# First expert layer: eight first tiles as straight code, the first of them gathered by token id

## What was changed

The eight first tiles are written out one after the other on every engine, without a loop or a branch between them. Further tiles, if any expert has them, are run ahead of them, behind one branch on the largest count (`most_of > TOK`), with weights loaded anew. Tiles are turned as 2 x 96 rows, not 128 + 64. The first tile's rows no longer come from `x_slots`: the attention result is stored to `x_dram` as it becomes ready, the token ids of expert 0's first 192 rows are made by comparing ranks with a row of numbers (`in_first`) and ten pairs of small matmuls, and two indirect gathers fetch them; the ten scatters follow on the same queue. The logits are partly summed during the last attention iteration, and routing steps are reordered. `keep_clock_wide` runs 16 matmuls instead of 80, and 8 more follow the branch. Four iotas are added to the constants. The last tile no longer turns rows for a next one.

```diff
--- before.py
+++ after.py
...
+        def any_more(eng):
+
+            eng.wait_ge(m["most_ready"], 1)
+            most = eng.value_load(most_of[0:1, 0:1], min_val=0, max_val=N)
+            return eng.If(most > TOK)
...
-            W1S, W2S = range(4), range(4, PIECES)
+            def store_x(b_, i0, i1):
+
+                rows = slice(b_ * S + START[i0], b_ * S + START[i1 - 1] + ROWS[i1 - 1])
+                sp.dma_start(x_dram[rows, :].rearrange("(i p) d -> p i d", p=ROWS[i0]),
+                             x_nat[0:ROWS[i0], b_ * NT + i0:b_ * NT + i1, 0:DM]).then_inc(m["x_stored"], 16)
+
+            sp.wait_ge(m["norm_done"], 2 * PAIR_UNITS)
+            store_x(0, 0, 1)
+            store_x(0, 1, NT)
+            W1S, W2S = (0, 1, 2, 3), (4, 5, 6, 7)
             stream(1, 1, W1S)
-            sp.wait_ge(m["route_ready"], 3)
+            for i in range(NT):
+                sp.wait_ge(m["norm_done"], 3 * PAIR_UNITS + NT + (i + 1))
+                store_x(1, i, i + 1)
+            def load_rows(row, signal):
+
+                sp.dma_start(x_rows[:, :, :], x_slots[bass.ds(row, TOK), 0:DM].rearrange("(g p) d -> p g d", p=ROWS_T)).then_inc(m[signal], 16)
+
+            sp.wait_ge(m["route_ready"], 4)
+            T = sp.alloc_register("sp_tile")
+            sp.reg_mov(T, 0)
+            with any_more(sp):
+                sp.wait_ge(m["scattered"], 16 * RT)
+                sp.wait_ge(m["slots_zeroed"], 16)
+                sp.wait_ge(m["first_loaded"], 16 * TURNS)
...
+            stream(1, 1, W2S[:2])
             sp.wait_ge(m["scattered"], 16 * RT)
             sp.wait_ge(m["slots_zeroed"], 16)
-
-            def load_rows(row):
-
-                for g, n in enumerate(TURN_ROWS):
-                    sp.dma_start(x_rows[0:n, g, :], x_slots[bass.ds(row + g * P, n), 0:DM]).then_inc(m["x_rows_loaded"], 16)
-
-            load_rows(0)
+            load_rows(expert_value(sp, off_of, 1, 0, N), "x_rows_loaded")
             sp.dma_start(pay[:, :, :], x_slots[0:N, DM:XROW].rearrange("(t p) c -> p t c", p=P)).then_inc(m["p2_loaded"], 16)
-            T = sp.alloc_register("sp_tile")
-            sp.reg_mov(T, 1)
-
-            def load_tile(row):
-
-                t = sp.snap(T, min_val=1, max_val=E1 + MAXT)
-                sp.wait_ge(m["xT_psum"], t * 2)
-                load_rows(row)
-                sp.reg_add(T, T, 1)
-
-            def offset_of(e):
-                return sp.value_load(off_of[0:1, bass.ds(e, 1)], min_val=0, max_val=N)
-
-            def expert(e, nxt, after, after2):
-
-                tiles = sp.value_load(tiles_of[0:1, bass.ds(e, 1)], min_val=1, max_val=MAXT)
-                with sp.If(tiles > 1):
-                    own = offset_of(e)
-                    load_tile(tile_start(own, 1))
-                with sp.If(tiles < 2):
-                    load_tile(offset_of(nxt))
-                stream(after[0], after[1], W2S, after[2])
-                stream(after2[0], after2[1], W1S, after2[2])
-                with sp.If(tiles > 1):
-                    with sp.Fori(2, MAXT) as j:
-                        with sp.If(j < tiles):
-                            own = offset_of(e)
-                            load_tile(tile_start(own, j))
-                    load_tile(offset_of(nxt))
-
-            with sp.Fori(0, E1 - 2) as e:
-                expert(e, e + 1, (e + 1, e + 1, False), (e + 2, e + 2, False))
-            expert(E1 - 2, E1 - 1, (E1 - 1, E1 - 1, False), (E1, 0, True))
-            expert(E1 - 1, 0, (E1, 0, True), (E1 + 1, 1, True))
+            stream(1, 1, W2S[2:])
+            stream(2, 2, W1S)
+            for e in range(1, E1):
+                if e < E1 - 1:
+                    sp.wait_ge(m["xT_psum"], (e + 1) * 2)
+                    load_rows(expert_value(sp, off_of, e + 1, 0, N), "x_rows_loaded")
+                n1, n2 = e + 1, e + 2
+                stream(n1, n1 % E1, W2S, n1 >= E1)
+                stream(n2, n2 % E1, W1S, n2 >= E1)
             stream(E1 + 1, 1, W2S, True)
...
+            pool.wait_ge(m["x_stored"], 16 * (2 + NT))
+            pool.wait_ge(m["first_id_ready"], 1)
+            for g_ in range(TURNS):
+                pool.indirect_dma_start(x_first[:, g_, :], None, x_dram[:, :],
+                                        bass.IndirectOffsetOnAxis(first_id[0:ROWS_T, g_:g_ + 1], 0)).then_inc(m["first_loaded"], 16)
...
-            with pool.Fori(0, E1 // 2) as pair:
-                e0 = pair * 2
-                for par in range(2):
-                    split_lo_last(e0 + (par + 1), 1 - par)
-
+            for e in range(E1):
+                split_lo_last(e + 1, (e + 1) % 2)
...
+            x_hi(0)
+            for e in range(E1):
+                tile(e, expert_value(act, off_of, e, 0, N), last=(e == E1 - 1), split=(e + 1, (e + 1) % 2))
...
+                if n == PAIR_UNITS:
+                    partial_logits()
+
+            def by_expert(r0, h0, h1):
+                return head_logits[:, r0:r0 + NT, h0 * E1:h1 * E1].rearrange("p r (h e) -> p r e h", h=h1 - h0)
+
+            def partial_logits():
+
+                dve.wait_ge(m["norm_done"], 3 * PAIR_UNITS + NT)
+                ve.tensor_reduce(r_["lg"][:, 0:NT, :], by_expert(0, 0, H), AX.X, ALU.add).then_inc(m["partial_logits"], 1)
+                ve.tensor_reduce(head_logits[:, NT:RT, H * E1:LOGITS], by_expert(NT, 0, H - 2), AX.X,
+                                 ALU.add).then_inc(m["partial_logits"], 1)
...
-            then(ve.tensor_reduce(r_["lg"][:, :, :], head_logits[:, :, :].rearrange("p r (h e) -> p r e h", h=H), AX.X, ALU.add))
+            dve.wait_ge(m["partial_logits"], 2)
+            then(ve.tensor_reduce(r_["lg"][:, NT:RT, :], by_expert(NT, H - 2, H + 1), AX.X, ALU.add))
 
             def over_e(ap):
                 return ap.unsqueeze(2).to_broadcast([P, RT, E1])
@@ -776,50 +859,59 @@
             lg, mx = r_["lg"][:, :, :], c_["mx"][:, :]
             then(ve.tensor_reduce(mx, lg, AX.X, ALU.max))
             then(ve.tensor_tensor(r_["eq"][:, :, :], lg, over_e(mx), ALU.is_equal))
-            then(ve.tensor_tensor(r_["sh"][:, :, :], lg, over_e(mx), ALU.subtract))
 
             then(ve.tensor_tensor(r_["val"][:, :, :], r_["eq"][:, :, :], descending[:, :, :], ALU.mult))
             then(ve.tensor_reduce(c_["mv"][:, :], r_["val"][:, :, :], AX.X, ALU.max))
             then(ve.tensor_tensor(r_["one"][:, :, :], r_["val"][:, :, :], over_e(c_["mv"][:, :]), ALU.is_equal))
-            for b_ in range(B):
-                then(ve.memset(r_["one"][64:P, b_ * NT, :], 0.0))
-            then(ve.tensor_copy(onehot[:, :, :], r_["one"][:, :, :]))
-            then(ve.tensor_reduce(e_["cnt"][:, :], r_["one"][:, :, :].rearrange("p r e -> p e r"), AX.X, ALU.add))
-            ve.tensor_copy(oh_sum[:, :], e_["cnt"][:, :]).then_inc(m["onehot_ready"], 1)
+            dve.wait_ge(m["sums_cleared"], 4 + B)
+            ve.tensor_tensor(onehot[:, :, :], r_["one"][:, :, :], valid[:, :, :], ALU.mult).then_inc(m["onehot_ready"], 1)
+            ve.tensor_tensor(r_["sh"][:, :, :], lg, over_e(mx), ALU.subtract).then_inc(m["shift_ready"], 1)
+            dve.wait_ge(m["onehot_ready"], 1)
+            then(ve.tensor_reduce(e_["cnt"][:, :], onehot[:, :, :].rearrange("p r e -> p e r"), AX.X, ALU.add))
+            ve.tensor_copy(oh_sum[:, :], e_["cnt"][:, :]).then_inc(m["counted"], 1)
+            dve.wait_ge(m["rank_ready"], 1)
+            rank = bank[2][:, 0:RT * E1].rearrange("p (r e) -> p r e", r=RT)
+            then(ve.scalar_tensor_tensor(out=first_slot[:, :], in0=rank[:, :, 0], scalar=1.0, in1=onehot[:, :, 0],
+                                         op0=ALU.add, op1=ALU.mult))
+            for r in range(RT):
+                ve.tensor_scalar(in_first[:, r, :], slot_row[:, :], first_slot[:, r:r + 1], None,
+                                 ALU.is_equal).then_inc(m["first_ready"], 1)
 
             dve.wait_ge(m["ex_done"], 1)
             then(ve.tensor_reduce(c_["sum"][:, :], r_["ex"][:, :, :], AX.X, ALU.add))
             then(ve.tensor_scalar(c_["eps"][:, :], c_["sum"][:, :], TINY, None, ALU.add))
             then(ve.reciprocal(x_nat[:, :, GATE], c_["eps"][:, :]))
-            dve.wait_ge(m["rank_ready"], 1)
-            rank = bank[2][:, 0:RT * E1].rearrange("p (r e) -> p r e", r=RT)
-            then(ve.tensor_copy(e_["all"][:, :], bank[2][:, 256:256 + E1]))
+            dve.wait_ge(m["token_psum"], 1)
+            ve.tensor_reduce(first_token[0:ROWS_T, :], half[3][0:ROWS_T, 0:2 * TURNS].rearrange("p (g v) -> p g v", v=2), AX.X,
+                             ALU.add).then_inc(m["first_step"], 1)
+            dve.wait_ge(m["first_step"], 1)
+            ve.tensor_copy(first_id[0:ROWS_T, :], first_token[0:ROWS_T, :]).then_inc(m["first_id_ready"], 1)
+            dve.wait_ge(m["count_ready"], 1)
+            then(ve.tensor_copy(e_["all"][:, :], half[2][:, 0:E1]))
             then(ve.tensor_tensor_scan(e_["incl"][:, :], e_["all"][:, :], e_zero[:, :], 0.0, ALU.add, ALU.add))
```

(211 more changed lines are left out.)

115 lines of the change are left out of this document (80 added, 35 removed).

## The program it belongs to

```python
scores = scale * np.matmul(q, k.transpose(0, 1, 3, 2))
scores = np.where(causal, -1e9, scores + np.minimum(bias, 0.0))
attn = softmax(scores)                       # sum + 1e-9 below
x = (attn @ v).transpose(0, 2, 1, 3).reshape(1152, 512)
# layer 1: w_gate 512x8, w1 8x512x1024, w2 8x1024x512
logits = x @ w_gate
expert_idx = np.argmax(logits, axis=1)
gate_w = softmax(logits)[np.arange(N), expert_idx]
for e in range(8):
    mask = expert_idx == e
    out[mask] = gate_w[mask, None] * (np.maximum(x[mask] @ w1[e], 0.0) @ w2[e])
# layer 2: every row through 4 experts, w1 4x512x1024, w2 4x1024x512
p = domain_probs / (domain_probs.sum(-1, keepdims=True) + 1e-9)
for e in range(4):
    y += p[:, e:e+1] * (np.maximum(out @ w1[e], 0.0) @ w2[e])
```

## Baseline

| | us |
|---|---|
| median of three runs | 765.71 (762.59 to 766.67) |
| the profiled execution | 767.17 |
| its span in the profile | 765.4 |
| PE busy | 726.6 (95%) |
| DVE busy | 318.8 (42%) |
| ACT busy | 264.0 (34%) |
| POOL busy | 159.8 (21%) |
| mean granted TensorE clock | 0.976 |

### One profiled run, no edit

One profiled execution on the slowest core, in us unless ns is written; L12 is line 12 of the kernel. 1 busy time (PEld: TensorE's weight loads), 2 busy tenths in 40 slices (PEclk: granted clock), 3 DMA queues, 4 the chain that ended last, 5 costly groups with the idle time before them and its releaser, 6 DMA issues.

```text
span 765.4 us, 13990 instructions
## 1 busy us (share of the span) xinstructions
PE 726.6 (95%) x4788; PEld 658.1 (86%) x4789; DVE 318.8 (42%) x820; ACT 264.0 (34%) x632; POOL 159.8 (21%) x174
## 2 busy tenths in 40 slices
PE   6989998789889999998999999999999999999996
PEld 5777777579889999997999989999998999989995
DVE  4787777505446666665331223312144121212211
ACT  3777777205435565653311113211133111111110
POOL 4666667131212222221110001100011000001101
PEclk9899999899889999999999999999999999999999
DMA  7735513145545766664420003300021000001001
GB/s 188 217 90 160 163 24 114 47 150 167 159 160 192 229 218 219 220 219 133 133 77 0 1 1 114 106 0 0 0 82 27 0 0 0 0 0 41 14 27 41
DMA packets 56053, 71.45 MB, mean 93 GB/s; under 512 B 33968, under 2 KB 33968, under 8 KB 55504
## 3 DMA queue, kind: packets, MB, share of 16 engines
q1 hardware_dynamic: 54384, 65.01, 28.0%
q0 software_dynamic: 1456, 4.76, 1.7%
q10 hardware_dynamic: 176, 1.22, 0.5%
HBM read 65.78 MB, written 5.19 MB: 93 GB/s over the span
## 4 chain that ended last, share of the span: by engine, by line
PE 84%; issue 8%; POOL 3%; SPq 1%; DVE 1%; DMA 1%; ACT 0%; DVEq 0%; POOLq 0%; ACTq 0%
PE bank L1143 27%; PE wide L1154 26%; PE bank L1091 9%; PE wide L1103 5%; PE bank L1027 4%; PE bank L1009 3%; PE wide L961 3%; PE wide L1105 2%; PE bank L992 2%; POOL w_lo L484 1%; POOL x_slots L475 1%; PE wide L966 1%; SPq L291 1%; PE bank L1072 1%; PE wide L935 1%
## 5 line engine op out<-in xcount | busy, mean ns | idle before, releaser
L484 POOL TENSOR_TENSOR w_lo<-stages,w_hi 128x1024 fp32r<-128x1024 f32 x22 | 58.0, 2635 | 370.6 <-ACT w_hi L609 370.6
L1143 PE MATMUL bank<-x2Th,w_hi 128*128 128x384 f32 (+1 forms) x384 | 129.9, 338 | 3.3 <-DVE x2Tl L846 3.3
L1143 PE MATMUL bank<-x2Tl,w_hi 128*128 128x384 f32 (+1 forms) x384 | 130.1, 339 | 0.0
L1143 PE MATMUL bank<-x2Th,w_lo 128*128 128x384 f32 (+1 forms) x384 | 129.5, 337 | 0.0
L1091 PE MATMUL bank<-xT,w_hi 128*128 128x192 f32 x512 | 99.8, 288 | 7.9 <-issue 6.2
L609 ACT ACTIVATE w_hi<-stages 128x1024 fp32r<-128x1024 f32 x88 | 93.0, 1057 | 15.4 <-DMA stages<-in_moe_w 15.2
L1091 PEld LDWEIGHTS bank<-xT,w_hi 128*128 128x128 f32 x512 | 86.8, 205 | 8.5 <-issue 8.5
L641 ACT ACTIVATE h_0h<-bank 128x384 fp32r<-128x384 f32 x48 | 23.6, 492 | 189.5 <-PE bank L1143 189.5
L879 DVE SCALAR_TENSOR_TENSOR h_0l<-bank,h_0h 128x384 fp32r<-128x384 f32 x48 | 26.8, 558 | 142.2 <-ACT h_0h L641 142.2
L827 DVE TENSOR_TENSOR w_lo<-stages,w_hi 128x1024 fp32r<-128x1024 f32 x66 | 80.4, 1219 | 7.0 <-ACT w_hi L609 7.0
L879 DVE SCALAR_TENSOR_TENSOR h_1l<-bank,h_1h 128x384 fp32r<-128x384 f32 x48 | 26.8, 558 | 130.2 <-ACT h_1h L641 130.2
(11 more groups left out here) (165 smaller groups left out, 1259.0 us busy)
## 6 DMA issues: line engine op xcount, KB each, us to landing
stages<-in_moe_w SPq DMA_DIRECT2D x96, 512.0 KB, 4.1
cum_bc<-cum_dram SPq DMA_DIRECT2D x3, 1152.0 KB, 9.3
x_rows<-x_slots SPq DMA_DIRECT2D x9, 256.0 KB, 2.9
q_nat<-in_q SPq DMA_DIRECT2D x16, 128.0 KB, 2.7
k_nat<-in_k SPq DMA_DIRECT2D x16, 128.0 KB, 3.6
v_nat<-in_v SPq DMA_DIRECT2D x16, 128.0 KB, 2.6
cum_bc<-cum_dram ACTq DMA_DIRECT2D x1, 1152.0 KB, 7.5
x_rows<-x_slots SPq DMA_DIRECT2D x9, 128.0 KB, 2.9
```

Source lines behind the costliest of these rows:

```text
L484: g.tensor_tensor(w_lo[par][:, c], stage[3][:, :], w_hi[par][:, c].bitcast(F32), ALU.subtract).then_inc(lo_done[3], 1)
L1143: last = te.matmul(bank[ft % 2][:, 0:CHUNK], w1_of((w_hi, w_lo)[st][par], kk, ft * P, P), x_mv, start=(n == 0), stop=(n == 11))
```

## Measured

Change in run time: -3.2%.

| | before | after |
|---|---|---|
| median, us | 764.34 (762.59 to 766.67, 4 runs) | 739.81 (737.78 to 741.07, 4 runs) |
| span of the profiled execution | 765.4 | 739.3 |
| PE busy | 726.6 | 705.4 |
| mean granted TensorE clock | 0.976 | 0.986 |
| code transfers on queue q8 | 20 | 27 |

The ratio is 0.9675, with a 95% interval from 0.9635 to 0.9715.

A forecast was written before the change was run, and what follows sets the result against it. TensorE was taken to bound the first expert layer, at 20.84 us per tile. The terms summed as 765.7 - 13 - 12.7 + 1.5 + 1 - 0.8 = 741.7, predicted as 742 us, range 734 to 753.

The forecast's parts named there:

- Ahead of the first tile: From attention's end to the first up matmul: gathering by token id starts it at 157.5 in place of 170.32, 13 us earlier.
- Between the first tiles: Before the second and third tiles: straight code removes two gaps and the lowered clock after each, 2 x (3.1 + 3.25) = 12.7 us.
- The lowered clock at the first tile: At the first tile: a longer idle stretch before it lowers its clock, costing 1.5 us more than now.
- Added stores, constants and sums: Work the change adds: stores, constants and partial sums cost about 1 us.
- The last tile's unneeded transposes: In the last first-layer tile: transposes no longer needed go, giving 0.8 us back.
- the forecast 170: Scatters go on to about 167; their rows land near 170, before the second tile's transposes near 175.
- The rival: At each of eight tiles: new straight code waits 6.3 us, ending near 772 us; slower by over 0.5% given 0.04.

## Looking back

### Why the prediction was right

The forecast was 742 us; the kernel takes 739.8. The cause is in two parts that add up. TensorE's straight code takes away two idle stretches of 3.1 us, each with a stretch of half clock behind it, and the code transfers at both ends of each mark them as waits for code: with that engine's loop and branch alone replaced by straight code the kernel took 752.2 us against 765.5, 13.3 us less. The gather by token id starts the first tile earlier: with the gather undone in the changed kernel (the rows loaded from the scattered copy, more clock-keeping matmuls to fill the time) it took 750.6 against 739.8, 10.8 us more. That the sum came within 2.2 us is in part luck: single terms were off by 1.5 and 3.4 us, and effects of 1.5 and 1.9 us that were not in the sum pull in opposite directions.

- **Ahead of the first tile, 13 us forecast.** Measured 11.5: the first up matmul came at 158.84 and not at the forecast 157.5. The ids were ready at 149.1, as forecast. What was mis-sized is the gather: two issues that end at 152.4 in place of 151.5, and landings 3.3 and 4.4 us after issue where I had used the scatter's 2.74, so that the rows were there at about 155.9 and not at 154.2. The transposes began only at 156.7, as TensorE was still at the last of its clock-keeping matmuls; from the landing to the first up matmul it then took 2.9 us, where the forecast had 3.3.
- **Between the first tiles, 2 x (3.1 + 3.25) = 12.7 us forecast.** The right engine and the right size: in the trace before, the two idle stretches are 3.09 and 3.08 us and the half clock behind them costs 3.31 and 3.25 us, 12.7 us in all, and none of it is left after the change. The reading of the cause was only half right. I took both gaps as the first pass over the loop's jumps. With the never-run branch removed and the loop kept, the kernel took 753.6 us with no gap, so the jump back is free there; and with the loop and such a branch put back into the changed kernel it took 740.5 us with no gap either, so a first skip is not enough. The same kernel with 138 never-run instructions placed ahead took 753.0 us and had both gaps, 2.74 and 3.49 us, which with the lowered clock behind them make 10.0 of the 12.5 us. It is the place of the skip in the code that decides. The changed kernel keeps one such skip, over the further tiles ahead of the first one. The forecast gave it no price; only 0.62 us of idleness put down to issue stands near it, and that it fell so was luck too.
- **What the traces add on the place.** TensorE's code comes in pieces of 0.0165 MB, 20 of them in the kernel before, each once. A skip over a tile's code is 1.3 to 1.4 pieces long; with gaps, code transfers stand at both ends of the gap. The times of the transfers at eight skips, five with a gap and three without, fit this reading: a skip stalls when it lands two pieces on, or when it comes just after a piece was asked for. The second half of it was added after the fact, since moving the original loop by 128 instructions took away one gap (760.6 us) where I had expected both to go. The exact rule of when a piece is asked for is not shown.
- The Trainium skill, "Runtime: NRT & Kernel Launch", section "Instruction fetch mechanics", says that code comes in blocks of 16 KiB, 256 instructions, and "Branching breaks sequential prefetch." The size agrees with the 0.0165 MB of a transfer here. The same section gives TensorE 128 KiB, 2048 instructions, in which this loop would fit, and still says that a taken branch out of "the current 2-page window" waits for a fetch. By that window the jump back of a loop longer than two pages would stall at each pass; the traces do not bear that out, as the later tiles of the kernel before lay 20.84 us apart, over a loop of some 1450 instructions.
- **The lowered clock at the first tile, 1.5 us of loss forecast.** It came out the other way in the profiled execution: TensorE ran at half clock from 145.7 to 152.5 during the clock-keeping matmuls and had its full clock from then on, through the first tile. The first tile of the kernel before had lost 1.9 us to half clock, so the term came out at -1.9 where +1.5 was forecast. In another kernel with the same start (loop and branch put back) the first 48 matmuls took 7.23 us in place of 5.36, so it moves by about 1.9 us from one execution or kernel to the next.
- **Added stores, constants and sums, about 1 us.** Attention ends 0.7 us later (143.0 against 142.3), which is part of the 11.5 us above. The dense layer takes 1.2 us more, of which 1.0 is its first 24 matmuls at a lowered clock (6.98 against 5.97 us).
- **The last tile's unneeded transposes, 0.8 us back.** The last tile took 1.06 us less, of which 0.82 are its transposes in the kernel before.
- **Not in the sum.** The first tile of the changed kernel lost up to 1.5 us to a late weight piece (22.07 us against 20.60); I had forecast no stall there. The scatters, pushed back by the gathers, were issued until 165.9 and landed at 170.5, near the forecast 170, the last in 5.70 us and not in 2.74; the load of that piece stood behind them. On the other side every tile is 0.24 us shorter, 1.9 us in all; 0.16 us of it are the eight transposes, which take 0.66 us with 2 x 96 rows where 0.82 us was taken with 128 + 64.
- The rival, that straight code waits for instructions at each of the eight tiles, did not come about: seven code transfers between 220 and 350 us lie under matmuls without a gap. Its forecast of 772 us was also added up wrongly: eight waits of 6.3 us on top of 741.7 end near 792.

### What to carry to other kernels

An idle stretch of about 3 us that is put down to issue, at the first pass over a branch and not at later ones, is worth a look at the queue that brings code: a transfer at each end of it points to a wait for code. A body that is seldom run belongs ahead of or behind the hot code, not between two tiles, since whether a skip over it stalls depends on how much code stands before it, and an edit elsewhere can turn it on or off. One skip is left then, in place of one behind each tile. A gap costs twice where it also lowers the clock: stretches of 2.7 to 3.5 us of idleness took another 1.9 to 3.3 us each here.

### What the runs showed that I had not expected

- 138 instructions that never run, placed ahead of a loop, brought back two gaps and 10.0 us; the kernel went from 740.5 to 753.0 us, the rest of it by time lost before the loop.
- Straight code is brought in at about one piece in 15 to 16.5 us of tiles (170.5, 187.0, 202.5, 219.0, 234.0 in the kernel after) at no cost in TensorE's time.
- In the kernel before, TensorE fell to half clock at about 171.7, 1.4 us after it had taken up the first tile, behind only 1.76 us of idleness; in the kernel after, 1.31 us of idleness and 0.62 us shortly before had no such effect. The other profiles go the same way: behind 1.4 us of idleness ahead of the first tile (straight code alone) the clock stayed full, behind 1.7 to 1.8 us (five kernels, among them the one before) the first tile ran in part at half clock.
